# Token sums by three products of rounded parts, four early gather buffers and one output buffer in the expert stage, with three reorderings

## What was changed

Each tile's token sum becomes three float32r products. VectorE rounds the scaled output tile `ys` and the gathered columns of U to high parts and subtracts to get the low parts (`z_split`), after the splits of the next tile's hidden values. The last two tiles keep the float32 product. One buffer `ys` takes the place of two and four early gather buffers take the place of five, so tiles 21 to 24 and 20 reuse early places. In `first_product` the products with the high part of x come before those with its low part. The last tiles are reordered. In the attention, ScalarE rounds the first weight piece two groups later.

```diff
-EARLY, LATE = 5, 16
+EARLY, LATE = 4, 16
...
             for group in range(GROUPS + T_LAG):
-                if turned_in(group) < PAIRS:
+                if group == 2 * T_LAG:
+                    round_first(0)
+                if 2 <= turned_in(group) < PAIRS:
                     round_first(turned_in(group) - 1)
...
+        def z_split(i):
+            u = xs(i)[:, DM:XW]
+            dve.wait_ge(xs_in[place(i)], landed(i))
+            if i:
+                dve.wait_ge(z_done, i)
+            dve.wait_ge(y_done, i + 1)
+            nc.vector.tensor_copy(ys_hi[:, :], ys[:, :]).then_inc(z_rounded, 1)
+            nc.vector.tensor_copy(us_hi[:, :], u).then_inc(z_rounded, 1)
+            dve.wait_ge(z_rounded, 2 * i + 2)
+            nc.vector.tensor_tensor(ys_lo[:, :], ys[:, :], ys_hi[:, :], ALU.subtract).then_inc(z_ready, 1)
+            nc.vector.tensor_tensor(us_lo[:, :], u, us_hi[:, :], ALU.subtract).then_inc(z_ready, 1)
...
         def tile(i):                                  # VectorE
...
+            if i == LAST_TILE:
+                hidT_split(i, 0)
+                y_evict(i - 1)
+                hidT_split(i, 1)
+                return
             if i:
                 y_evict(i - 1)
             for half in range(2):
-                ...
+                hidT_split(i, half)
+            if i:
+                z_split(i - 1)
...
         def first_product(i):
-            pe.wait_ge(xT_done, i + 1)
+            pe.wait_ge(xT_hi_done, i + 1)
...
-                for c in range(DC):
-                    for j, (x, w) in enumerate(((xT_hi, hi), (xT_hi, lo), (xT_lo, hi))):
+                for lo_x in range(2):
+                    if lo_x and half == 0:
+                        pe.wait_ge(xT_done, i + 1)
+                    for c in range(DC):
+                        for x, w in ((xT_lo, hi),) if lo_x else ((xT_hi, hi), (xT_hi, lo)):
...
                 if half == 0 and i >= 2:
                     rank_sums(i - 2)
...
         def rank_sums(i):
-            pe.wait_ge(y_done, i + 1)
-            nc.tensor.matmul(hand.ps_z[:, :], xs(i)[:, DM:XW], ys[i % 2][:, :], start=(i == 0),
-                             stop=(i == LAST_TILE), skip_group_check=True).then_inc(z_done, 1)
+            if i < LAST_TILE - 1:
+                pe.wait_ge(z_ready, 2 * i + 2)
+                parts = ((us_hi, ys_hi), (us_hi, ys_lo), (us_lo, ys_hi))
+                products = [(u[:, :], y[:, :]) for u, y in parts]
+            else:
+                pe.wait_ge(y_done, i + 1)
+                products = [(xs(i)[:, DM:XW], ys[:, :])]
+            for j, (u, y) in enumerate(products):
+                ins = nc.tensor.matmul(hand.ps_z[:, :], u, y, start=(i == 0 and j == 0),
+                                       stop=(i == LAST_TILE), skip_group_check=True)
+            ins.then_inc(z_done, 1)
...
         def tile(i):                                  # TensorE
             first_product(i)
+            if i == LAST_TILE:
+                second_product(i - 1, turn_hidden)    # its transposes between the two halves
+                return
...
-        rank_sums(LAST_TILE - 1)
-        second_product(LAST_TILE)
+        last_product()                                # first half, rank_sums(LAST_TILE - 1), second half
         rank_sums(LAST_TILE)
```

More of the change, by code:

```diff
@@ L898, in __init__ @@
         self.v_clear, self.v_in = sem("v_clear"), sem("v_in")
-        self.ys_out = [sem(f"ys_out{n}") for n in range(2)]
+        self.ys_out = sem("ys_out")
         self.raw_used, self.y_ps, self.z_done = sem("raw_used"), sem("y_ps"), sem("z_done")
-        self.ys_stores = [len(range(n, MAX_TILES, 2)) for n in range(2)]
 def experts(nc, block, ctx, own, hand, weights, probabilities, idx, prob_slot, tile_rank1, rank_tiles, routed, x_out, u_in, w1, w2, x_dram, ys_dram,
@@ L919, in experts @@
     w_raw = [hand.xw_raw[:, n, :] for n in range(RAW)]
-    ys = [sb(f"ys{n}", [P, DM]) for n in range(2)]
+    ys = sb("ys", [P, DM])
+    ys_hi = sb("ys_hi", [P, DM], FR)
+    us_hi, us_lo = sb("us_hi", [P, XW - DM], FR), sb("us_lo", [P, XW - DM], FR)
     xs_early = sb("xs_early", [P, EARLY, XW])
     xT_hi, xT_lo = sb("xT_hi", [P, DM], FR), sb("xT_lo", [P, DM], FR)
-    hid = sb("hid", [P, FF])
+    hid_first = sb("hid0", [P, BANK])
+    with nc.sbuf_tensor("hid1", [P, BANK], FP) as hid_second:
+        pass
+    ys_lo = sb("ys_lo", [P, DM], FR)
+    hid = hid_first, hid_second
     hidT_hi, hidT_lo = sb("hidT_hi", [P, FF], FR), sb("hidT_lo", [P, FF], FR)
@@ L938, in experts @@
     y_done = sem("y_done")
+    z_rounded, z_ready = sem("z_rounded"), sem("z_ready")
     passed = sem("passed_x")
@@ L944, in place, with landed @@
     def place(i):
-        return i % (EARLY + LATE)
+        return i if i < EARLY + LATE else (i - EARLY - LATE) % EARLY
+    def landed(i):
+        return 16 * sum(1 for n in range(i + 1) if place(n) == place(i))
     def xs(i):
@@ L980, in gather @@
             if i >= EARLY + LATE:
-                pool.wait_ge(z_done, i - EARLY - LATE + 1)
+                pool.wait_ge(z_done, max(n for n in range(i) if place(n) == place(i)) + 1)
             nc.gpsimd.indirect_dma_start(out=xs(i), out_offset=None, in_=x_dram,
@@ L994, in _ @@
             split(rank, range(PR))
-            if 3 <= rank < 3 + MAX_TILES - EARLY - LATE:
-                gather(EARLY + LATE + rank - 3)
+            if 2 <= rank < 2 + EARLY:
+                gather(EARLY + LATE + rank - 2)
+            if rank == EXPERTS - 1:
+                gather(LAST_TILE)
     @block.scalar
@@ L1043, in store @@
             sp.wait_ge(y_done, i + 1)
-            sp.dma_start(ys_dram[i * P:(i + 1) * P, :], ys[i % 2][:, :]).then_inc(ys_out[i % 2], 16)
+            sp.dma_start(ys_dram[i * P:(i + 1) * P, :], ys[:, :]).then_inc(ys_out, 16)
         def load_w1(j):
@@ L1058, in _ @@
         for i in range(LAST_TILE + 1):
+            if i:
+                sp.wait_ge(ys_out, 16 * i)
+            if i == LAST_TILE - 1:
+                sp.wait_ge(hand.v_clear, 1)
+                for g in range(3):
+                    sp.dma_start(hand.v_raw[RANK * g:RANK * (g + 1), P // 2:P // 2 + SEQ], V).then_inc(hand.v_in, 16)
             store(i)
@@ L1064, in _ @@
                 load_mixer(i - LAST_TILE + 5)
[L1065 to L1068, removed]
     @block.vector
@@ L1081, in y_evict, with hidT_split @@
                 dve.wait_ge(routed["prob"], 1)
[L1082 to L1085, removed]
+            if i:
+                dve.wait_ge(ys_out, 16 * i)
+                if i == LAST_TILE:
+                    dve.wait_ge(z_done, i)
+            ps = ps_x if i == LAST_TILE else ps_y
+            nc.vector.tensor_scalar(ys[:, :], ps[:, :], prob_slot[:, i:i + 1], None, ALU.mult).then_inc(y_done, 1)
+        def z_split(i):
+            u = xs(i)[:, DM:XW]
+            dve.wait_ge(xs_in[place(i)], landed(i))
+            if i:
+                dve.wait_ge(z_done, i)
+            dve.wait_ge(y_done, i + 1)
[4 more added lines that the diff above has]
+            nc.vector.tensor_tensor(us_lo[:, :], u, us_hi[:, :], ALU.subtract).then_inc(z_ready, 1)
+        def hidT_split(i, half):
+            cols = slice(BANK * half, BANK * (half + 1))
+            dve.wait_ge(t_ps, 2 * i + half + 1)
+            nc.vector.tensor_copy(hidT_hi[:, cols], ps_t[half][:, :]).then_inc(t_hi_done, 1)
+            dve.wait_ge(t_hi_done, 2 * i + half + 1)
+            nc.vector.tensor_tensor(hidT_lo[:, cols], ps_t[half][:, :], hidT_hi[:, cols], ALU.subtract).then_inc(t_done, 1)
         def tile(i):
             for half in range(2):
-                cols = slice(BANK * half, BANK * (half + 1))
                 dve.wait_ge(h_ps[half], i + 1)
-                nc.vector.tensor_scalar(hid[:, cols], ps_h[half][:, :], 0.0, None, ALU.max).then_inc(hid_done[half], 1)
+                nc.vector.tensor_scalar(hid[half][:, :], ps_h[half][:, :], 0.0, None, ALU.max).then_inc(hid_done[half], 1)
             if i < LAST_TILE:
                 xT_split(i + 1)
+            if i == LAST_TILE:
[3 more added lines that the diff above has]
+                return
             if i:
@@ L1115, in x_transposes @@
         def x_transposes(i):
-            pe.wait_ge(xs_in[place(i)], 16 * (i // (EARLY + LATE) + 1))
+            pe.wait_ge(xs_in[place(i)], landed(i))
             if i:
@@ L1139, in first_product @@
                     pe.wait_ge(hid_done[half], i)
-                for c in range(DC):
-                    hi, lo = (bass.ds((rank1 % 2) * (4 * WC) + lo * WC + c * FF + BANK * half, BANK) for lo in range(2))
-                    xc = slice(P * c, P * (c + 1))
-                    for j, (x, w) in enumerate(((xT_hi, hi), (xT_hi, lo), (xT_lo, hi))):
-                        ins = nc.tensor.matmul(ps_h[half][:, :], x[:, xc], weights[:, w], start=(c == 0 and j == 0), stop=(c == DC - 1 and j == 2))
+                for lo_x in range(2):
+                    if lo_x and half == 0:
+                        pe.wait_ge(xT_done, i + 1)
```

(53 more changed lines are left out.)

## The computation

```python
# attention with a bias, x: (4, 576, 512); then one expert of eight per token
for b in range(B):
    for s in range(S):
        ...                                          # e: the token's expert, p: softmax of its gates
        h = np.maximum(x[b, s] @ w1[e], 0.0)         # 512 -> 1024
        out[b, s] = p[e] * (h @ w2[e])               # 1024 -> 512
# then a mixer: tokens are mixed by a product of rank 32, channels by two layers
xt = x.transpose(0, 2, 1)
h = xt @ U @ V                                       # x^T U is the "token sum"
u = x + h.transpose(0, 2, 1)
return u + np.maximum(u @ w_ch1, 0.0) @ w_ch2
```

## The kernel as it stood

| what | value |
|---|---|
| median of three runs | 1024.1 us |
| profiled execution | 1026.06 us, its span 1024.2 us |
| TensorE (PE) busy | 988.2 us, 96% of the span |
| VectorE (DVE) busy | 423.7 us, 41% |
| ScalarE (ACT) busy | 297.8 us, 29% |
| GpSimd (POOL) busy | 364.7 us, 36% |
| TensorE's granted clock, 0 to 26 / 26 to 52 / 52 to 78 us | 1.00 / 0.87 / 1.00 |
| ScalarE idle before its first `round_first` (L343), until 27.72 us | 9.12 us, ended by the transfer pre_raw<-in_w |
| chain that ended last, TensorE's share | 71% |

### Its profile

How to read it: one execution, slowest core, us unless ns; L and a number is a source line. 1 busy time by engine, 2 the same in 40 slices (tenths; PEclk the granted TensorE clock), 3 DMA queues, 4 the chain that set the end, 5 groups by cost and what they waited for, 6 DMA issues and landing times.

```text
span 1024.2 us, 16114 instructions
## 1 busy us (share of the span) xinstructions
PE 988.2 (96%) x5719; PEld 794.6 (78%) x5719; DVE 423.7 (41%) x1015; ACT 297.8 (29%) x694; POOL 364.7 (36%) x514
## 2 busy tenths in 40 slices
PE   5899999998999999999999979999999999999998
PEld 3677777776777777787777769888888888888887
DVE  5477777757344444444444435321221212122111
ACT  1677777770303332223100016311111111110110
POOL 5778777721677775557300024310010001000000
PEclk9899999999999999999999999999999999999999
DMA  7577656512586654436202343020020002001001
GB/s 170 131 193 178 166 155 165 150 47 59 151 260 184 174 178 151 131 115 186 73 21 95 112 142 114 1 62 1 1 83 1 1 1 83 1 1 42 0 1 42
DMA packets 119393, 97.84 MB, mean 96 GB/s; under 512 B 83762, under 2 KB 86195, under 8 KB 119316
## 3 DMA queue, kind: packets, MB, share of 16 engines
q1 hardware_dynamic: 99604, 54.45, 19.2%
q10 hardware_dynamic: 16272, 29.43, 10.0%
q0 software_dynamic: 3440, 12.91, 4.2%
HBM read 79.52 MB, written 17.54 MB: 95 GB/s over the span
## 4 chain that ended last, share of the span: by engine, by line
PE 71%; DVE 3%; DMA 2%; issue 0%; POOL 0%; ACT 0%; DVEq 0%; POOLq 0%
PE ps_hm L1459 19%; PE ps_ym L1475 15%; PE ps_y L1161 13%; PE ps_h L1144 13%; PE ps_z L1475 4%; PE ps_t L1182 2%; PE ps_z L1167 2%; PE ps_x L1120 1%; DMA xw_raw<-in_w 1%; DMA xs_early<-x_dram,idx 1%; PE ps_ut L1445 1%; DMA x<-ys_dram,slot_flat 0%; PE ps_u L1436 0%; DVE in_row L781 0%; DVE hidT_lo L1101 0%
## 5 line engine op out<-in xcount | busy, mean ns | idle before, releaser
L965 POOL TENSOR_TENSOR weights<-xw_raw,weights 128x512 fp32r<-128x512 f32 x112 | 143.5, 1290 | 68.6 <-ACT weights L1026 67.1
L1359 DVE SCALAR_TENSOR_TENSOR hT_lo<-ps_hm,hT_hi 128x512 fp32r<-128x512 f32 (+1 forms) x80 | 51.0, 638 | 251.0 <-ACT hT_hi L1414 250.9
L1144 PE MATMUL ps_h<-weights,xT_hi 128*128 (+1 forms) x400 | 139.1, 429 | 1.6 <-DVE xT_lo L1076 1.6
L1414 ACT ACTIVATE hT_hi<-ps_hm 128x512 fp32r<-128x512 f32 (+1 forms) x80 | 44.4, 555 | 295.9 <-PE ps_hm L1459 295.7
L1161 PE MATMUL ps_y<-weights,hidT_hi 128*128 (+1 forms) x400 | 128.1, 401 | 2.3 <-DVE hidT_lo L1101 1.9
L1026 ACT CAST weights<-xw_raw 128x512 fp32r<-128x512 f32 x112 | 68.9, 620 | 189.4 <-DMA xw_raw<-in_w 105.8
L1280 POOL DMA_INDIRECT x<-ys_dram,slot_flat x18 | 17.0, 947 | 293.7 <-DMA out_y<-x 182.7
L1459 PE MATMUL ps_hm<-uT_hi,wa_hi 128*128 128x512 f32 (+1 forms) x320 | 119.5, 373 | 0.4 <-DVE wa_lo L1316 0.4
L1459 PE MATMUL ps_hm<-uT_hi,wa_lo 128*128 128x512 f32 (+1 forms) x320 | 117.9, 368 | 0.0
L1459 PE MATMUL ps_hm<-uT_lo,wa_hi 128*128 128x512 f32 (+1 forms) x320 | 117.8, 368 | 0.0
L1144 PEld LDWEIGHTS ps_h<-weights,xT_hi 128*128 128x128 f32 x400 | 74.1, 190 | 27.1 <-issue 12.8
(11 more groups left out here) (208 smaller groups left out, 1640.1 us busy)
## 6 DMA issues: line engine op xcount, KB each, us to landing
xw_raw<-in_w ACTq DMA_DIRECT2D x112, 256.0 KB, 2.9
cum_bc<-cum_dram SPq DMA_DIRECT2D x32, 288.0 KB, 3.9
ys_dram<-ys SPq DMA_DIRECT2D x25, 256.0 KB, 3.0
out_y<-x SPq DMA_DIRECT2D x18, 256.0 KB, 2.1
q_raw<-in_q SPq DMA_DIRECT2D x32, 128.0 KB, 2.5
k_raw<-in_k SPq DMA_DIRECT2D x32, 128.0 KB, 2.5
v_raw<-in_v SPq DMA_DIRECT2D x32, 128.0 KB, 3.1
pre_raw<-in_w SPq DMA_DIRECT2D x16, 256.0 KB, 3.8
```

Source lines behind the costliest of these rows:

```text
L965: nc.gpsimd.tensor_tensor(piece(rank, p, 1), w_raw[(k - 1) % RAW], piece(rank, p, 0), ALU.subtract).then_inc(raw_used, 1)
L1144: ins = nc.tensor.matmul(ps_h[half][:, :], x[:, xc], weights[:, w], start=(c == 0 and j == 0), stop=(c == DC - 1 and j == 2))
L1359: nc.vector.scalar_tensor_tensor(hT_lo[g % RING][:, 0:w], ps_h[g % 2][:, 0:w], 0.0, hT_hi[g % RING][:, 0:w], ALU.max, ALU.subtract).then_i ...
L1414: nc.scalar.activation(hT_hi[g % RING][:, 0:w], ps_h[g % 2][:, 0:w], ACT.Relu).then_inc(h_hi_done, 1)
```

## Measured

Run time went up by 3.7%.

| | before | after |
|---|---|---|
| median | 1024.09 us (1021.15 to 1024.62, 4 runs) | 1062.21 us (1053.84 to 1065.36, 4 runs) |
| span of the profiled execution | 1024.2 us | 1062.7 us |
| its mean granted clock | 0.993 | 0.985 |

The kernel became slower: the ratio is 1.0366, with a 95% interval of 1.0299 to 1.0432. The four runs after differ more than those of before, and with their clock: 1053.84 us at a mean granted clock of 0.995, 1059.92 at 0.988, 1064.50 at 0.985, 1065.36 at 0.984.

The account below looks back on a forecast made before the run. TensorE was taken to set the pace in the expert stage, with a new wait per tile: 1024.1 + 33 - 3.7 - 8 - 2.5 - 0.7 is about 1042 us, between 1032 and 1050.

Parts of the forecast that it names:

- a sum that doesn't wait: Expert stage: if VectorE finishes z_split early enough, only the gains are left, about 1009 us; chance of faster 0.07.
- the price of that wait: Each expert tile: 1.3 to 1.7 us, mostly TensorE idle before the token sum; at 1.45, 23 tiles lose 33 us.
- VectorE's four operations: z_split: two wide operations of 0.6 to 0.7 us, or 0.35 if copying is quicker, two narrow of about 0.2.
- the attention: Attention: TensorE's 6.7 us wait goes, with part of the low clock behind it; together about 8 us gained.
- the reordered end: End of the experts: hides the 1.9 us wait for the hidden split; with surroundings about 2.5 us gained.
- the start of the experts: Start of the expert stage: gains some 0.7 us.
- The three products instead of a float32 matmul: Token sum on TensorE: three matmuls take 0.70 us against 0.86; saves 0.16 us in each of 23 tiles, 3.7 us.

## Afterwards

### Why the prediction was right in its direction and wrong in its size

The prediction was 1042 us, between 1032 and 1050; the kernel took 1062.21. Point by point:

- **The main cause was named: TensorE waits in every tile for the token sum's rounded parts.** TensorE wants the sum right behind the first half of the product, and VectorE starts the split only behind the last hidden split. The changed kernel shows 23 such waits, 41.9 us; they are the main cause of the 38 us lost. With the sum moved behind both halves, and VectorE's work unchanged, 1.0 us of them was left and the kernel took 1012.90 us against 1025.15 of the kernel before, where the forecast had about 1009 for a sum that doesn't wait. With the float32 sum put back instead it took 1014.24 us.
- **The step that failed is the price of that wait, "1.3 to 1.7 us" in every tile, "taken as 1.45, 23 tiles lose 33 us".** It priced VectorE's four operations as if nothing disturbed them in any tile. GpSimd's weight splits beside them, and the clock behind longer waits, stood in the sum at nothing, without a reason. The runs showed:
  - Undisturbed, the price was right, and by luck. The four operations took 1.40 us and TensorE's wait was 1.20. But such a tile took 14.73 us, and with the sum moved 13.26, so it cost 1.47. The other 0.27 us are the stop and the start: the last matmul before the wait is shown 0.39 us long, while in a stream the next would start after 0.23, and the first sum matmul is followed after 0.34 instead of 0.23. A wait priced too long and a restart left out cancel. With GpSimd's subtractions for six of the seven experts' weights that it splits left out, the waits were 27.9 us and the kernel took 1041.42 us: the forecast of 1042 fits a kernel without GpSimd's interference.
  - While GpSimd splits weights, VectorE's casts and subtractions between SBUF tiles are held up: 0.22 us became 3.18, and 0.69 became 1.64. That made the mean wait 1.82 us (41.9 over 23). It is 14.0 us of waits that the forecast lacked; without GpSimd's subtractions every such operation took its shortest time, within 0.07 us.
  - The long waits brought the low clock. Behind the wait of 2.14 us at 344.51 us, matmuls of 512 columns started 0.43 us apart instead of 0.23, the lower of the two levels of 1.2 and 2.4 GHz, for about 4 us. Of the nine waits of 2.14 us and more, six were followed by such a stretch, and each of these six tiles is 1.3 to 1.9 us longer than 13.26 us, its wait and the 0.27 make it: 9.1 us in all. The granted clock was 0.91 and 0.83 in the two stretches from 300 to 340 us and 0.96 from 340 to 500; in the three runs without long waits it was 1.00 there. Leaving out GpSimd's subtractions shortened the span by 22.4 us, of which 14.0 are waits; the 8.4 left agree with the 9.1.
- **The gains were sized well in sum, less well in their parts.** With the float32 sum put back the kernel gained 10.9 us on the one before, and 11.2 were forecast for the attention, the reordered end and the start of the experts. In the profiled execution of the changed kernel the attention gained 10.3 us (the same transposes at its end start at 204.43 us instead of 214.74) where 8 were forecast. The end gained about 1.1 of 2.5: its last stretch lost 2.4 us, but the tile ahead of it grew by 1.3. The start of the experts gained about 2 of 0.7, an estimate from the second token sum: it starts 9.6 us earlier than before (290.02 against 299.61) in spite of 2.6 us of waits. The three products instead of a float32 matmul save 0.18 us in a tile, 0.16 forecast.
- **The sum with measured terms.** 41.9 us of waits, 6.2 (23 times 0.27) for the restarts and 9.1 for the clock make 57.2. Less 4.1 (23 times 0.18), 10.3 for the attention, about 2.1 for the start, 1.1 for the end and 1.0 by which the stage behind the experts is shorter, 38.6 us are left. The spans differ by 38.5.

The Trainium skill, "SBUF — State Buffer", section "Who interferes with whom", says that VectorE and GpSimd share a pair of SBUF ports under an exclusive lock; that between a GpSimd instruction and a VectorE copy or cast in a two-port mode, or between a GpSimd instruction that reads SBUF and a VectorE instruction with two SBUF inputs, the one that is issued later waits for the whole of the other; and that a VectorE instruction with at most one SBUF input outside those modes doesn't contend. This case agrees: the two casts and two subtractions of the split were held up (up to 3.18 and 1.64 us), and the subtractions of the hidden splits, which read one operand in PSUM, took 0.69 us in all 50 cases. That the two casts run in a two-port mode is not shown by itself; from SBUF to SBUF 512 columns took 0.42 us, and from PSUM 0.68.

The Trainium skill, "TensorE: Matmul & The Clock Gate", section "What's actually happening", says that TensorE's clock is throttled by default and released by activity, at 1.2 GHz when idle and 2.4 GHz when busy. The rows agree with the two levels: 0.43 us instead of 0.23 between matmuls behind the wait at 344.51. Why waits of equal length went both ways, no run here shows.

### What to carry to other kernels

When an operation is replaced by a cheaper one that needs new preparation on another engine, compare the moment at which the preparation ends with the moment at which the in-order engine asks for it; here 0.18 us saved in a tile was lost eight times over by asking 1.2 us too early, and moving the question by half a product removed 40.9 of 41.9 us of waits. Work between SBUF tiles on VectorE that must be in time should be priced with what GpSimd does at that moment: VectorE's evictions of PSUM kept their times beside GpSimd's subtractions, and the operations between SBUF tiles did not. In this kernel idle time of TensorE cost its own length, 0.27 us for each restart, and, behind six of the nine longest waits, the clock.

### What the runs showed of the hardware that was not expected

- A held-up VectorE instruction can lose more than one turn: the cast of 3.18 us began at 321.86 us during GpSimd's gather (321.48 to 322.44) and ended at 325.04, when the first two of three back-to-back subtractions, about 1.23 us each, were over.
- The low clock didn't follow each long wait: behind 2.14 us at 344.51 us matmuls ran at half speed, behind 2.14 us at 440.79, 488.59 and 519.38 us they kept 0.23 us from start to start. All five waits from 2.26 to 5.12 us were followed by the low level, and none of those up to 1.59 us was. What decides at 2.14 us was not settled here. The four runs after (1053.84 to 1065.36 us) stand in the order of their clocks; that this is the same effect is not shown, since only one of them was profiled.
